# Six experts of the second pass: the first matrix product of two chunks of features as seven block products

**Profile.** How to read it: one execution, slowest core, us unless ns; L and a number is a source line. 1 busy time by engine, 2 the same in 40 slices (tenths; PEclk the granted TensorE clock), 3 DMA queues, 4 the chain that set the end, 5 groups by cost and what they waited for, 6 DMA issues and landing times.

```text
span 1276.3 us, 19203 instructions
## 1 busy us (share of the span) xinstructions
PE 1233.0 (97%) x6859; PEld 1103.8 (86%) x6859; DVE 765.9 (60%) x1376; ACT 644.3 (50%) x1171; POOL 507.8 (40%) x297
## 2 busy tenths in 40 slices
PE   4888999999999999999999999999999998999998
PEld 4787889999999999998888999889998887898776
DVE  6999998899999930455222222213131317887776
ACT  4667776677767753432222221222222226888776
POOL 1867865555655577743433223332223320000000
PEclk8689999999999999999999999999999999999999
DMA  9034333232323332432322222212213121222330
GB/s 165 9 91 147 119 100 92 92 116 91 108 90 108 107 100 84 131 108 66 99 91 83 66 90 66 88 52 87 69 54 102 52 65 50 71 79 72 94 124 34
DMA packets 150485, 112.10 MB, mean 88 GB/s; under 512 B 34832, under 2 KB 124944, under 8 KB 150416
## 3 DMA queue, kind: packets, MB, share of 16 engines
q1 hardware_dynamic: 150416, 111.19, 28.3%
HBM read 104.09 MB, written 7.08 MB: 87 GB/s over the span
## 4 chain that ended last, share of the span: by engine, by line
PE 80%; DVE 8%; ACT 7%; POOL 2%; issue 2%; DMA 1%; SPq 0%; ACTq 0%; POOLq 0%; DVEq 0%
PE ps L650 31%; PE ps L664 30%; PE ps L559 4%; PE ps L917 4%; PE ps L895 3%; PE ps L530 3%; PE ps L540 2%; DVE top L1246 1%; DVE work L1248 1%; ACT m_d L1177 1%; ACT m_r L1180 1%; PE ps L519 1%; ACT m_a L1175 1%; ACT m_r L1182 1%; DVE m_r L1442 1%
## 5 line engine op out<-in xcount | busy, mean ns | idle before, releaser
L1553 POOL TENSOR_TENSOR w_lo<-w_raw,w_hi 128x1024 fp32r<-128x1024 f32 x138 | 332.4, 2409 | 397.6 <-ACT w_hi L947 397.5
L1359 DVE SCALAR_TENSOR_TENSOR h_lo<-ps,h_hi 128x384 fp32r<-128x384 f32 (+2 forms) x120 | 66.6, 557 | 338.4 <-ACT h_hi L1143 338.4
L650 PE MATMUL ps<-x_hi,w_hi 128*128 128x384 f32 (+3 forms) x768 | 258.7, 337 | 1.6 <-DVE h_lo L1359 1.5
L650 PE MATMUL ps<-x_hi,w_lo 128*128 128x384 f32 (+3 forms) x768 | 257.9, 336 | 0.0
L650 PE MATMUL ps<-x_lo,w_hi 128*128 128x384 f32 (+3 forms) x768 | 257.0, 335 | 0.0
L1143 ACT ACTIVATE h_hi<-ps 128x384 fp32r<-128x384 f32 (+2 forms) x120 | 59.0, 492 | 377.0 <-PE ps L650 377.0
L947 ACT ACTIVATE w_hi<-w_raw 128x1024 fp32r<-128x1024 f32 (+1 forms) x172 | 179.6, 1044 | 0.5 <-DMA w_raw<-in_k 0.5
L1246 DVE MAX8 top<-work 128x8 f32<-128x576 f32 x216 | 152.3, 746 | 0.0
L650 PEld LDWEIGHTS ps<-x_hi,w_hi 128*128 128x128 f32 x768 | 144.3, 188 | 6.7 <-issue 2.2
L650 PEld LDWEIGHTS ps<-x_lo,w_hi 128*128 128x128 f32 x768 | 144.4, 188 | 4.1 <-issue 0.2
L650 PEld LDWEIGHTS ps<-x_hi,w_lo 128*128 128x128 f32 x768 | 144.1, 188 | 1.2
(11 more groups left out here) (135 smaller groups left out, 2281.0 us busy)
## 6 DMA issues: line engine op xcount, KB each, us to landing
w_raw<-in_moe_w SPq DMA_DIRECT2D x288, 256.0 KB, 2.9
w_raw<-in_moe_w_in SPq DMA_DIRECT2D x32, 256.0 KB, 2.8
w_raw<-in_moe_w_out SPq DMA_DIRECT2D x32, 256.0 KB, 3.0
spill<-y_out SPq DMA_DIRECT2D x5, 768.0 KB, 3.8
y_in<-spill SPq DMA_DIRECT2D x5, 768.0 KB, 4.4
q_parts<-in_q SPq DMA_DIRECT2D x18, 128.0 KB, 3.3
vones<-in_v SPq DMA_DIRECT2D x8, 256.0 KB, 5.0
out<-acc SPq DMA_DIRECT2D x8, 256.0 KB, 2.7
```

Of the source, the lines that this page charges most:

```text
L650: last = nc.tensor.matmul(ps[:, bank, 0:w], wt[:, s, 0, c * P:(c + 1) * P], xt[:, c, token:token + w], start=(n == 0), stop=(n == len(term ...
L1359: v_.scalar_tensor_tensor(out=hidden_bc(h_lo, f, at, w), in0=ps[:, bank, 0:w], scalar=0.0, in1=hidden_bc(h_hi, f, at, w), op0=ALU.max, op1 ...
L1553: g_.tensor_tensor(w_lo[:, s, :, :].rearrange("p a n -> p (a n)"), w_raw[:, s, :, :].rearrange("p a n -> p (a n)"), w_hi[:, s, :, :].rearr ...
```

**Old kernel.**

| what | value |
|---|---|
| median of 3 runs | 1276.85 us (1276.22 to 1277.13) |
| the profiled execution: its time, its span | 1278.46 us, 1276.3 us |
| busy over the span: PE, PEld, DVE, ACT, POOL | 97%, 86%, 60%, 50%, 40% |
| PE, share of the chain that ended last | 80% |
| 800 to 860 us, all of it in the changed stage: busy PE, PEld, DVE, ACT, POOL | 60.00, 54.00, 11.94, 13.50, 18.20 us |
| the same stretch: granted clock | 1.00 |
| 560 to 620 us: busy PE, DVE, POOL | 58.47, 31.64, 20.98 us |
| 1040 to 1100 us: busy PE, DVE, ACT | 55.34, 38.68, 36.46 us |

**Reference program.**

```python
def _moe_ref(x, w_gate, w1, w2):          # N, D, E, F = 1152, 512, 8, 1024
    ...                                   # P: gates [N, E] by 8 rounds of row and column sums
    out = np.zeros((N, D), dtype=np.float32)
    for e in range(E):
        h = np.maximum(x @ w1[e], 0.0)    # [1152, 1024]
        ye = h @ w2[e]                    # [1152, 512]
        out += P[:, e:e + 1] * ye
    return out

def reference(q, k, v, ...):
    x = attention_with_top_32(q, k, v)    # 2 batches, 8 heads, 576 tokens, 64 wide
    x = _moe_ref(x, ...)
    return _moe2_ref(x, ...)              # x @ w_in, h * tanh(softplus(h)), @ w_out
```

**Patch.** Experts 2 to 7 of the second pass take two chunks of features at a time (a pair; four pairs in an expert). For a pair "up" is a product of 2 by 2 blocks: two halves of the 512 inputs, two chunks of features, two halves of the tokens. It is computed from seven block products of six matmuls each instead of eight. Three of them take sums of blocks of the weights, which GpSimd makes for every pair (`weight_sums`) and which are split like the weights; others take sums of blocks of x, which VectorE makes once, during expert 1, and which overwrite blocks of x there. The products alternate between PSUM banks 0 and 1. VectorE combines them in SBUF (`m_r`) with seven additions for a pair, ScalarE copies the first product and applies the relus, and the low parts are now made from `m_r`. The 36 matmuls of "down" of the last pair stand between the seven products, five or six after each. The additions of the finished banks to `acc` stand between the additions of the first pair of the next expert, tile by tile. Loads, high parts and low parts are made apart for the up weights and the down weights of a pair, and the input of the last stage's first two weight chunks is split after the last pair.

```diff
+        def x_sums(hi, lo):
+            return [((hi[:, 0:2, 0:BT], lo[:, 0:2, 0:BT])), ((hi[:, 2:4, 0:BT], lo[:, 2:4, 0:BT])),
+                    ((hi[:, 0:2, X_2], lo[:, 0:2, X_2])), (x4_hi[:, :, :], x4_lo[:, :, :])]
...
+            def load_pair(e, p):
+                sp.wait_ge(w_lo_done, lo_up(e, p) - RING)
+                for f in (2 * p, 2 * p + 1):
+                    load_up(f % RING, w1_v[e, :, :, f * P:(f + 1) * P])
+                sp.wait_ge(w_lo_done, lo_down(e, p) - RING)
+                for f in (2 * p, 2 * p + 1):
+                    load_down(f % RING, w2[e, f * P:(f + 1) * P, :])
...
+            def down_pair(e, p):
+                pe.wait_ge(w_lo_done, lo_down(e, p))
+                in_order = isinstance(e, int) and (e, p) == (E - 1, NP - 1)
+                seen = set()
+                for chunk, half in ((0, 0), (1, 0), (0, 1), (1, 1)) if in_order else ((0, 0), (1, 1), (0, 1), (1, 0)):
+                    pe.wait_ge(hs_lo, 4 * number(e, p) + {(0, 0): 1, (1, 1): 2, (0, 1): 3, (1, 0): 4}[chunk, half])
+                    hi, lo = hidden_of(h_hi, p, chunk, half), hidden_of(h_lo, p, chunk, half)
+                    for r in range(BLK):
+                        t = BLK * half + r
+                        if p == 0 and t not in seen:
+                            pe.wait_ge(yb_added, 2 * BLK * e + place(t) + 1)
+                        final = p == NP - 1 and t in seen
+                        for last in down_terms((2 * p + chunk) % RING, hi[:, r * P:(r + 1) * P], lo[:, r * P:(r + 1) * P],
+                                               t, p == 0 and t not in seen, final):
+                            yield
+                        seen.add(t)
+                        if (chunk, half, r) == ((1, 1, 2) if in_order else (1, 0, 2)):
+                            last.then_inc(w_used, 2)
+                        elif final:
+                            last.then_inc(y_final, 1)
+            def products(e, p, downs, count):
+                s, g, q = 2 * (p % 2), number(e, p), p % 2
+                given = [0]
+                x1, x2, x3, x4 = x_sums(x_hi, x_lo)
+                def x(c, tokens):
+                    return x_hi[:, c:c + 2, tokens], x_lo[:, c:c + 2, tokens]
+                def w(chunk, c):
+                    return tuple(t[:, s + chunk, 0, c * P:(c + 2) * P] for t in (w_hi, w_lo))
+                def t(i):
+                    return t_hi[:, q, i, :], t_lo[:, q, i, :]
+                def product(n, bank, xs, ws):
+                    terms = [(wt, xt, c) for c in range(2) for wt, xt in ((ws[0], xs[0]), (ws[0], xs[1]), (ws[1], xs[0]))]
+                    for i, (wt, xt, c) in enumerate(terms):
+                        last = nc.tensor.matmul(ps[:, bank, 0:BT], wt[:, c * P:(c + 1) * P], xt[:, c, :],
+                                                start=(i == 0), stop=(i == len(terms) - 1))
+                    last.then_inc(prod, 1)
+                    while given[0] < count * n // PRODUCTS:
+                        next(downs)
+                        given[0] += 1
+                pe.wait_ge(w_lo_done, lo_up(e, p))
+                begin = isinstance(e, int) and (e, p) == (FROM, 0)
+                if begin:
+                    pe.wait_ge(gate_step, sums_read(ITERS - 1))
+                else:
+                    pe.wait_ge(c_done, 4 * g)
+                product(1, HB_BANK, x(0, X_1), w(0, 0))
+                pe.wait_ge(t_lo_done, g + 1)
+                if begin:
+                    pe.wait_ge(hb_lo, units_bc(FROM - 1, NF - 1) + TWO)
+                    pe.wait_ge(xs_lo, 2)
+                product(2, HB_BANK + 1, x2, t(T2))
+                pe.wait_ge(s1_done, g + 1)
+                product(3, HB_BANK, x(2, X_1), w(0, 2))
+                pe.wait_ge(s2_done, 2 * g + 1)
+                if begin:
+                    pe.wait_ge(xs_lo, 4)
+                product(4, HB_BANK + 1, x3, t(T3))
+                pe.wait_ge(c_done, 4 * g + 1)
+                product(5, HB_BANK, x1, t(T1))
+                pe.wait_ge(s3_done, g + 1)
+                product(6, HB_BANK + 1, x(2, X_2), t(T4))
+                pe.wait_ge(s2_done, 2 * g + 2)
+                product(7, HB_BANK, x4, w(1, 2))
+                for _ in downs:
+                    pass
...
+            steps_down = 2 * 2 * BLK * 3
+            products(FROM, 0, last_plain_down(), (2 * BLK - skip_bc(FROM - 1)) * 3)
+            with pe.Fori(FROM, E - 1) as e:
+                for p in range(NP):
+                    products(e + (p + 1) // NP, (p + 1) % NP, down_pair(e, p), steps_down)
...
+            def split_up(e, p):
+                for f in (2 * p, 2 * p + 1):
+                    act.wait_ge(raw_in[f % RING], 16 * fills(BC0, e, f))
+                s = 2 * (p % 2)
+                copy(w_hi[:, s:s + 2, 0, :], w_raw[:, s:s + 2, 0, :]).then_inc(w_hi_done, 1)
+            def split_sums(e, p):
+                act.wait_ge(t_sums, 3 * number(e, p) + 3)
+                copy(t_hi[:, p % 2, :, :], t_raw[:, :, :]).then_inc(t_hi_done, 1)
+            def split_down(e, p):
+                for f in (2 * p, 2 * p + 1):
+                    act.wait_ge(raw_down[f % RING], 16 * fills(BC0, e, f))
+                act.wait_ge(w_used, RING + PLAIN - 2 + 2 * number(e, p))
+                s = 2 * (p % 2)
+                copy(w_hi[:, s:s + 2, 1, :], w_raw[:, s:s + 2, 1, :]).then_inc(w_hi_done, 1)
...
+            def hidden_pair(e, p, following=True):
+                g = number(e, p)
+                after = (e + (p + 1) // NP, (p + 1) % NP)
+                act.wait_ge(prod, PRODUCTS * g + 1)
+                copy(m_r[:, 0, 0:BT], ps[:, HB_BANK, 0:BT]).then_inc(s1_done, 1)
+                split_down(e, p)
+                act.wait_ge(c_done, 4 * g + 1)
+                nc.scalar.activation(hidden_of(h_hi, p, 0, 0), m_r[:, 0, 0:BT], ACT.Relu).then_inc(hs_hi, 1)
+                if following:
+                    split_up(*after)
+                    split_sums(*after)
+                act.wait_ge(c_done, 4 * g + 2)
+                nc.scalar.activation(hidden_of(h_hi, p, 1, 1), m_r[:, 3, 0:BT], ACT.Relu).then_inc(hs_hi, 1)
+                act.wait_ge(c_done, 4 * g + 3)
+                nc.scalar.activation(hidden_of(h_hi, p, 0, 1), m_r[:, 2, 0:BT], ACT.Relu).then_inc(hs_hi, 1)
+                act.wait_ge(c_done, 4 * g + 4)
+                nc.scalar.activation(hidden_of(h_hi, p, 1, 0), m_r[:, 1, 0:BT], ACT.Relu).then_inc(hs_hi, 1)
...
+            def hidden_pair(e, p):
+                g = number(e, p)
+                h11, u2, u3, h22 = (m_r[:, i, 0:BT] for i in range(4))
+                even, odd = ps[:, HB_BANK, 0:BT], ps[:, HB_BANK + 1, 0:BT]
+                begin = isinstance(e, int) and e == FROM
+                def low(n, chunk, half, h):
+                    dve.wait_ge(hs_hi, 4 * g + n)
+                    v_.scalar_tensor_tensor(out=hidden_of(h_lo, p, chunk, half), in0=h, scalar=0.0,
+                                            in1=hidden_of(h_hi, p, chunk, half), op0=ALU.max,
+                                            op1=ALU.subtract).then_inc(hs_lo, 1)
+                def add(i):
+                    if p == 0 and (not begin or i < 2 * BLK - skip_bc(FROM - 1)):
+                        add_tile(e - 1, i)
+                dve.wait_ge(prod, PRODUCTS * g + 2)
+                dve.wait_ge(s1_done, g + 1)
+                if not (begin and p == 0):
+                    dve.wait_ge(hs_lo, 4 * g)
+                v_.tensor_tensor(u2, odd, h11, ALU.add).then_inc(s2_done, 1)
+                dve.wait_ge(prod, PRODUCTS * g + 3)
+                v_.tensor_tensor(h11, even, h11, ALU.add).then_inc(c_done, 1)
+                low(1, 0, 0, h11)
+                dve.wait_ge(prod, PRODUCTS * g + 4)
+                dve.wait_ge(s2_done, 2 * g + 1)
+                v_.tensor_tensor(u3, odd, u2, ALU.add).then_inc(s3_done, 1)
+                dve.wait_ge(prod, PRODUCTS * g + 5)
+                dve.wait_ge(s3_done, g + 1)
+                v_.tensor_tensor(h22, even, u3, ALU.add).then_inc(c_done, 1)
+                v_.tensor_tensor(u2, even, u2, ALU.add).then_inc(s2_done, 1)
+                add(0)
+                add(1)
+                dve.wait_ge(prod, PRODUCTS * g + 6)
+                v_.tensor_tensor(u3, odd, u3, ALU.add).then_inc(c_done, 1)
+                low(2, 1, 1, h22)
+                add(2)
+                add(3)
+                dve.wait_ge(prod, PRODUCTS * g + 7)
+                dve.wait_ge(s2_done, 2 * g + 2)
+                v_.tensor_tensor(u2, even, u2, ALU.add).then_inc(c_done, 1)
+                low(3, 0, 1, u3)
+                low(4, 1, 0, u2)
+                add(4)
+                add(5)
+                if p == 1:
+                    add_spilled(e - 1)
...
+            hidden_lo(1, 1)
+            x_added(1, x_a, *x_block(X_2, 0), ALU.add)
+            x_added(2, x_c, *x_block(X_2, 2), ALU.add)
+            hidden_lo(1, 2)
+            x_added(3, x_c, x_a, x_c, ALU.add, after=2)
```

(147 more changed lines are left out.)

161 lines of the change are left out of this document (86 added, 75 removed).

**Predicted.** TensorE, busy without a gap at the full clock, was taken to bound the changed stage. 1276.9 - 25 (matmuls saved) + 8 (6 for additions to acc, 2 for sums of x and seam) = 1260 us, 1252 to 1271 us in 8 of 10 cases.

**Effect.** New time over old: 0.9893, so faster.

The changed kernel takes 1262.91 us (median, 1261.49 to 1266.03) against 1276.99 us for the kernel before in the same rounds. The ratio is 0.9893, with a 95% interval of 0.9873 to 0.9912: 1.1% faster, 14 us.

A forecast was written before the change was run, and what follows sets the result against it.

The forecast's parts named there:

- The saving of 25 us: Up on TensorE: six of 48 matmuls fewer per pair of chunks, 1.05 us of 16.8 us, 25 us over 24 pairs.
- GpSimd keeps up, with 9.6 of 15.7 us a pair: GpSimd passes over about 4,096 elements a pair instead of 2,048, 9.6 us of about 15.7 us, so it keeps up.
- A low part of 1.1 us, since it waits for GpSimd: VectorE's four low parts a pair, both inputs now in SBUF: estimated 1.1 us each, from the 1.51 us addition from y_in.
- About 1 us for an expert, 6 us in all, because additions to `acc` stand in VectorE's queue: First two pairs of an expert: additions to acc delay VectorE's additions that gate later products, about 1 us, 6 us in all.
- Perhaps 2 us for the sums of x and the seam: Making the sums of x in expert 1, and the seam at both ends, cost perhaps 2 us more.
- The strongest way to slower: VectorE and GpSimd block each other in SBUF, every pair stalls TensorE 1.5 us: 36 us more, 1288 us; slower had 0.08.

**Why the prediction was right, and where its terms were off.**

The forecast was 1260 us, between 1252 and 1271 us; the kernel takes 1262.9 us, 14 us less than before. The main cause: TensorE bounds this stage and has 144 matmuls fewer, 24 pairs of chunks times six, at 0.175 us each: 25.1 us. Running the seventh product of each pair twice puts exactly these matmuls back; it gave 1283.1 us, and the second pass took 18.5 us longer. That fits the 25.1 us less 6.4 us: the waits in the five later experts went (3.8 us), and the first two pairs lost 3.4 instead of 6.0 us.

Of the 25.1 us, 10.5 us are lost again, 9.8 of them at seven waits of TensorE for VectorE, which combines the products and comes late: two waits at the first pair of all and one at the first pair of each of the five experts behind it. The forecast had the same mechanism, and 8 us for it. That the sum came out so near is in part luck: of its two terms one was too large (6 us, measured 3.8) and the other too small (2 us, measured 6.0).

- **The saving of 25 us** was right. Six matmuls of 384 columns took 1.05 us before and after, also where they stand between matmuls of 512 columns and alternate between two banks.
- **GpSimd keeps up, with 9.6 of 15.7 us a pair.** Right as a sum: it was busy for 216.30 of 340 us, 10.0 us a pair. But a share says nothing on when: putting the low part of the down weights ahead of the sums of weight blocks, with no work added or taken, made the kernel take 1257.2 us, 5.7 us less than the change by the medians (7.0 us in the second pass of the traces). With that order and a further GpSimd operation of 1.3 us in each pair, at 11 of 15.7 us, it was 1263.5 us again.
- **A low part of 1.1 us, since it waits for GpSimd.** The mechanism was right and the size near: 0.90 us on average. (By its own terms VectorE's work was 8.3 us a pair, not 8.4; nothing rests on that.) It isn't an average that counts, though. A low part took 0.55 us when GpSimd was idle, 1.66 us when it started 0.05 us after a GpSimd operation of 1.30 us, and 1.84 us when it fell into one of 2.40 us; of 42 that started while GpSimd was at work, 41 ended 0.41 to 0.42 us after its operation. The 1.51 us from which the 1.1 us were estimated were such an average too: in the kernel before, the three additions from `y_in` of an expert took 0.74, 2.90 and 0.74 us, and the long one had started 0.14 us after a GpSimd operation. The Trainium skill (SBUF — State Buffer, "SBUF: two separate sides") says that a VectorE instruction with two inputs in SBUF and a GpSimd one that reads SBUF lock each other out for a whole instruction. The 41 of 42 low parts agree with it.
- **About 1 us for an expert, 6 us in all, because additions to `acc` stand in VectorE's queue.** The place was right, and the size was 0.77 us in each of five experts, 3.8 us in all. The cause was only half right. Ahead of the last combination stood two additions, 1.4 us, and a low part that GpSimd made 1.1 us longer; taking away either of the two was enough for this wait of 0.43 us. With the new order on GpSimd the additions stayed where they are and TensorE had no wait from 680 to 1020 us. Moving two additions behind the last combination also took this wait away, but made down wait 0.5 us for the bank they read.
- **Perhaps 2 us for the sums of x and the seam.** This is the term that was mis-sized: the first two pairs cost 6.0 us. (About 1 us of the term before, for the first of the six experts, belongs to the same place.) The prediction took the cover of the steady state, 5 matmuls of down behind each product, for the first pair too, but its products have only 12 matmuls of down of expert 1 between them, one or two behind each. There were two waits, 0.9 and 3.0 us, and 1.5 us lost at a lower clock after the second. The 0.9 us stood behind a low part of 2.44 us that GpSimd held up. Making the sums of x earlier took this wait away, by shifting the low part off the GpSimd operation, and left the second wait at 2.9 us. The second fell to 2.2 us with the new order on GpSimd, and to 0.9 us with two additions to `acc` behind the last combination as well. Of these last 0.9 us, about 0.7 us are time in which the last combination stood behind a low part of 0.90 us that GpSimd held up again, as the trace shows it. Whether more matmuls of down between the products would hide them was not tried.
- **The strongest way to slower**, 1.5 us of stall in every pair from VectorE and GpSimd holding each other up, didn't come. They did hold each other up, with a low part of 1.6 to 1.7 us in 21 of the 24 pairs, but where no additions to `acc` stood behind it, TensorE had no wait: 1.2 us of down and another product hid it.

Putting the cures together (the new order on GpSimd, the earlier sums of x, two additions of the first pair later) gave 1255.5 us, ratio to the kernel before 0.9827 (0.9810 to 0.9843). The second pass is then 22.9 us shorter than before, of the 25.1 us that the removed matmuls are worth. The new order makes nearly all of that; what the two other edits add is below what the medians resolve.

**What to carry to other kernels.**

When a change trades matmuls for work on other engines, check each wait at its place in the pipeline: above all the first round, where less work covers the new chain, and the rounds in which periodic work stands in the same queue. Before moving work between engines, look at when GpSimd and two-input VectorE operations in SBUF meet; reordering independent GpSimd operations cost nothing here and gave 5.7 us on top of the 14 us. A mean duration hides such meetings: look at the shortest and the longest of a group. When a cure moves an operation behind the one that was late, look for who waits for what was moved.

**What the runs showed of the hardware that was not expected.**

- Some waits of TensorE at the first pair were followed by matmuls at a lower clock, others were not. In the kernel after, the window of 7 us behind the wait of 3.0 us has a granted clock of 0.76, and matmuls of 512 columns started 0.43 us apart instead of 0.23 us for about 3 us, the pace of 1.2 instead of 2.4 GHz. The wait of 2.9 us (sums of x earlier) and the one of 3.4 us (one more GpSimd operation) were followed by the same, with a granted clock of 0.95 over 645 to 680 us in all three; the waits of 2.2, 2.0 and 1.7 us left it at 1.00.
- A gap in TensorE's work costs more than the idle time that the profile shows: around a wait of 0.43 us the starts of matmuls were 0.77 us further apart in all than in a stretch without one, 0.59 us across the gap and the rest in the two or three matmuls behind it.
- Operations of VectorE with one input in PSUM weren't held up by GpSimd: the additions from PSUM to `acc` stayed between 734 and 751 ns in all 40 cases of the kernel after, 26 of which started while a GpSimd operation was under way. Low parts took 0.54 to 2.44 us.
- GpSimd is held up as well: an operation of 128x1024 that took 2.40 us elsewhere took 3.13 us where it started while VectorE made a low part of x, with both inputs in SBUF.
